# A recurrence and two feed-forward layers in tiles of 480 columns in place of 512

## The edit

The tile is 480 columns wide. The first tile holds what is left, 320 columns, and twelve tiles follow: 13 tiles and 104 steps where there were 12 and 96, and 4992 matmuls where there were 4608. The PSUM tiles keep rows of 512 columns, so that each chunk still begins at a bank; the two last copies out of PSUM name the columns that are used. The SBUF tiles are 480 wide.

```diff
--- before.py
+++ after.py
@@ -9,7 +9,9 @@
 ACT = mybir.ActivationFunctionType
 
 P = 128
-TOK = 512
+TOK = 480
+
+BANK = 512
 GC = 2
 Q_ONE = 1.0 + 1e-6
 
@@ -75,10 +77,10 @@
         carry = coef[:, 10:12]
         q_one = coef[:, 12:13]
 
-        h1 = ctx.enter_context(nc.psum_tensor("h1", [P, GC, TOK], F32))
-        y1 = ctx.enter_context(nc.psum_tensor("y1", [P, KD, TOK], F32))
-        h2 = ctx.enter_context(nc.psum_tensor("h2", [P, GC, TOK], F32))
-        y2 = ctx.enter_context(nc.psum_tensor("y2", [P, KD, TOK], F32))
+        h1 = ctx.enter_context(nc.psum_tensor("h1", [P, GC, BANK], F32))
+        y1 = ctx.enter_context(nc.psum_tensor("y1", [P, KD, BANK], F32))
+        h2 = ctx.enter_context(nc.psum_tensor("h2", [P, GC, BANK], F32))
+        y2 = ctx.enter_context(nc.psum_tensor("y2", [P, KD, BANK], F32))
 
         coef_in, coef_ready = sem("coef_in"), sem("coef_ready")
         f_loaded, x_loaded = [sem(f"f_loaded{k}") for k in range(KD)], sem("x_loaded")
@@ -326,7 +328,7 @@
             def y_copy_last():
                 act.wait_ge(y_half[0], 1)
                 act.wait_ge(y_stored, 16 * (TILES - 1))
-                act.activation(y_sb[:, 0, :], y2[:, 0, :], ACT.Copy).then_inc(y_last[0], 1)
+                act.activation(y_sb[:, 0, :], y2[:, 0, 0:TOK], ACT.Copy).then_inc(y_last[0], 1)
 
             def y_copy(t):
                 act.wait_ge(down2_done, (t + 1) * STEPS)
@@ -528,7 +530,7 @@
                     g2_rest(n - LAG_RELU)
             dve.wait_ge(y_half[1], 1)
             dve.wait_ge(y_stored, 16 * (TILES - 1))
-            nc.vector.tensor_copy(y_sb[:, 1, :], y2[:, 1, :]).then_inc(y_last[1], 1)
+            nc.vector.tensor_copy(y_sb[:, 1, :], y2[:, 1, 0:TOK]).then_inc(y_last[1], 1)
 
         @block.gpsimd
         def _(pool):
```

## What the kernel has to compute

```python
sig = 1.0 / (1.0 + np.exp(-f_logit))
f = lower_bound[None, None, :] + (1.0 - lower_bound[None, None, :]) * sig
i = 1.0 - f
for t in range(S):
    h = f[:, t] * h + i[:, t] * x[:, t]
    y[:, t] = h
...
h = x @ w_in                      # 256 -> 2048
P = a[0] + a[1] * h + a[2] * h2 + a[3] * h3
Q = 1.0 + np.abs(b[0]) * np.abs(h) + np.abs(b[1]) * h2
g = P / (Q + 1e-06)
return (g @ w_out).astype(np.float32)
...
h = x @ w_in                      # the second layer
r = np.maximum(h, 0.0)
g = r * r
return (g @ w_out).astype(np.float32)
```

## Baseline

| | before |
|---|---|
| median time | 1110.44 us |
| profiled execution, its own time | 1110.56 us |
| its span | 1108.7 us |
| PE busy | 1055.2 us, 4608 matmuls |
| DVE busy | 976.0 us |
| ACT busy | 886.4 us |
| granted TensorE clock, mean | 0.984 |
| from 30 to 60 us: PE, DVE busy | 21.87, 28.58 of 30 us |
| from 240 to 330 us: PE, DVE, ACT busy | 90.00, 83.86, 75.21 of 90 us |

### One profiled run, no edit

How to read it: one execution, slowest core, us unless ns; L and a number is a source line. 1 busy time by engine, 2 the same in 40 slices (tenths; PEclk the granted TensorE clock), 3 DMA queues, 4 the chain that set the end, 5 groups by cost and what they waited for, 6 DMA issues and landing times.

```text
span 1108.7 us, 12085 instructions
## 1 busy us (share of the span) xinstructions
PE 1055.2 (95%) x4608; PEld 875.5 (79%) x4608; DVE 976.0 (88%) x818; ACT 886.4 (80%) x894; POOL 246.4 (22%) x108
## 2 busy tenths in 40 slices
PE   3757999999999999999999999999999999999998
PEld 2546887888888888888888888888888888888887
DVE  7997999999999999899899899899999999887722
ACT  6766987878878887888888788888888887878664
POOL 1323341212122221212121222212121222212000
PEclk9888999999999999999999999999999999999999
DMA  9100000000001001001000000000000100000000
GB/s 328 46 19 20 1 19 20 17 10 29 20 9 29 20 10 29 1 20 38 1 20 21 19 20 20 20 20 20 20 20 10 29 20 1 1 20 0 1 20 20
DMA packets 16601, 27.83 MB, mean 25 GB/s; under 512 B 1185, under 2 KB 6049, under 8 KB 16545
## 3 DMA queue, kind: packets, MB, share of 16 engines
q1 hardware_dynamic: 15856, 25.80, 7.3%
q10 hardware_dynamic: 688, 1.28, 0.3%
HBM read 20.84 MB, written 6.23 MB: 24 GB/s over the span
## 4 chain that ended last, share of the span: by engine, by line
PE 85%; DVE 10%; issue 3%; ACT 2%; DMA 0%; POOL 0%; DVEq 0%; ACTq 0%
PE h L221 43%; PE y L221 42%; DVE p_sb L462 2%; DVE lin_sb L459 2%; DVE g_hi L469 1%; DVE q_sb L471 1%; DVE gate_sb L428 1%; DVE p_sb L478 1%; ACT q_sb L364 1%; DVE g_lo L480 0%; DVE relu_sb L475 0%; DVE hid_sb L434 0%; ACT lin_sb L362 0%; DVE x_lo L447 0%; DMA gate_sb<-f_logit_dram 0%
## 5 line engine op out<-in xcount | busy, mean ns | idle before, releaser
L561 POOL TENSOR_TENSOR g_lo<-relu_sb,g_hi 128x1024 fp32r<-128x1024 f32 (+1 forms) x85 | 203.4, 2393 | 708.4 <-ACT q_sb L364 694.1
L221 PE MATMUL h<-x_hi,win_hi 128*128 128x512 f32 (+1 forms) x768 | 301.6, 393 | 32.2 <-DVE x_lo L502 16.1
L221 PE MATMUL y<-g_hi,wout_hi 128*128 128x512 f32 (+1 forms) x768 | 301.2, 392 | 18.2 <-POOL g_lo L554 14.4
L221 PE MATMUL h<-x_lo,win_hi 128*128 128x512 f32 (+1 forms) x768 | 300.3, 391 | 0.0
L221 PE MATMUL h<-x_hi,win_lo 128*128 128x512 f32 (+1 forms) x768 | 300.2, 391 | 0.0
L221 PE MATMUL y<-g_lo,wout_hi 128*128 128x512 f32 (+1 forms) x768 | 300.2, 391 | 0.0
L221 PE MATMUL y<-g_hi,wout_lo 128*128 128x512 f32 (+1 forms) x768 | 299.9, 391 | 0.0
L346 ACT ACTIVATE relu_sb<-h 128x1024 f32<-128x1024 f32 (+1 forms) x96 | 97.8, 1018 | 142.1 <-PE h L221 124.9
L221 PEld LDWEIGHTS h<-x_hi,win_hi 128*128 128x128 f32 x768 | 146.6, 191 | 63.5 <-issue 21.1
L221 PEld LDWEIGHTS y<-g_hi,wout_hi 128*128 128x128 f32 x768 | 145.9, 190 | 50.8 <-issue 16.6
L459 DVE TENSOR_TENSOR lin_sb<-lin_sb,h 128x1024 f32<-128x1024 f32 (+1 forms) x96 | 115.2, 1200 | 70.4 <-ACT q_sb L364 70.3
(11 more groups left out here) (42 smaller groups left out, 957.7 us busy)
## 6 DMA issues: line engine op xcount, KB each, us to landing
gate_sb<-f_logit_dram SPq DMA_DIRECT2D x22, 256.0 KB, 2.6
hid_sb<-x_dram SPq DMA_DIRECT2D x11, 512.0 KB, 3.8
out_dram<-y_sb SPq DMA_DIRECT2D x10, 512.0 KB, 2.8
wout_raw<-moe_w_out_dram SPq DMA_DIRECT2D x8, 512.0 KB, 10.1
win_raw<-moe_w_in_dram SPq DMA_DIRECT2D x6, 512.0 KB, 9.2
win_raw<-moe_w_in_dram ACTq DMA_DIRECT2D x2, 512.0 KB, 6.9
out_dram<-y_sb SPq DMA_DIRECT2D x2, 256.0 KB, 2.0
hid_sb<-x_dram SPq DMA_DIRECT2D x1, 448.0 KB, 7.1
```

What stands on the lines that cost most here:

```text
L221: last = nc.tensor.matmul(dst, w[wi], m[mi], start=start and i == 0, stop=stop and i == 2)
L561: nc.gpsimd.tensor_tensor(lo, act2, hi.bitcast(F32), ALU.subtract).then_inc(g2lo_done, 1)
```

## A guess before measuring

The prediction took TensorE to bound the kernel behind the first tile and VectorE to limit the ramp. It summed 1110.4 + 24 (more matmuls) - 19 (shorter ramp) = 1115 us, between 1107 and 1121.

## Timing with the edit

Change in run time: +2.0%.

The changed kernel takes 1132.82 us (median of 4 runs, 1131.08 to 1133.96) against 1110.5 us before: a ratio of 1.0197 with a 95% interval of 1.0181 to 1.0213. It is 22 us slower, where a loss of 5 was forecast, and lies outside the range.

What follows compares the result with a forecast made beforehand.

Steps and rivals of the forecast that it cites:

- The pitch of the narrower matmul: Twelve full tiles, where TensorE is the limit: 480-column matmuls start every 213 ns against 226.7 at 512, +24 us in all.
- A floor of 203 ns from the weight load, so that 320 columns gain nothing: First tile's matmuls: a weight load of 0.19 us beside each keeps the pitch at 203 ns, at 320 columns as at 448.
- the rival that would bring the time down to 1106 us: Tile 0's second layer: 320-column matmuls at about 147 ns, 168 giving back 9 us; 0.13 was the chance of any faster kernel.
- The ramp shrinks by 19 us up to step 12: Ramp: shorter VectorE operations -13 us, work ahead of the first matmul 3 us, steps up to the twelfth 2 to 3.
- The limit behind the ramp stays with TensorE: Steps behind the ramp: TensorE's last 10.2 us and VectorE's 9.5 us, so TensorE still sets the time.
- Slower, as the steady stretch pays more than the ramp gives: Whole kernel: +24 us where TensorE is the limit against -19 us in the ramp, a little slower; chance of slower 0.67.

## Review

### Why the prediction was wrong

The main cause of the 22 us: a matmul of a full tile costs TensorE 17.2 ns over its columns at 480 columns, and 13.3 ns at 512, on top of there being 384 more of them. The price over the columns is the distance from one start to the next less the columns at 2.4 GHz; a step is one round of the four stages, 48 matmuls. The time for the columns alone is the same in both kernels, 384 x 6080 / 2.4 GHz = 972.8 us. The price over them was 4224 x 13.3 + 384 x 16.2 (tile 0, 448 columns at 202.9 ns) = 62.5 us and became 4608 x 17.2 + 384 x 13.3 = 84.4 us: +21.9 us, for a measured +22.3. What is left of the span, TensorE's waits and its early stretches at a granted clock of 0.5, is 73.4 us before and 73.8 after. By the same prices, an estimate, about 4 of the 21.9 us come from the number of matmuls, 15.4 us from the width (3.33 ns x 4608) and 2.5 us from the rows of 1920 bytes (0.55 ns x 4608).

- **The pitch of the narrower matmul** is the step that failed. The prediction took 213 ns for 480 columns and gave no row for it; that is the price of 512 columns, 13.3 ns, carried over. 217.2 was measured, and 4608 x 4.2 ns = 19.4 us is more than the miss of 18. Three runs show that between 480 and 512 columns the width sets 3.3 ns of it. Streaming 480 of 512 columns in the old kernel gave 216.7 ns; 480 columns in the kernel of 13 tiles with the old row length gave 216.7; and streaming 512 columns in that same kernel, the last 32 of them zeros, gave 226.7, with the old price back. With the old row length alone the changed kernel took 1129.67 us, so the placing of the tiles in SBUF was worth 3 us of 22. The trace of before held a warning: by the 13.3 ns of the full tiles, tile 0's 448 columns should have started every 200 ns, and they took 203. The prediction, which by columns alone had 198 ns, put the rest down to a floor by the weight load.
- **A floor of 203 ns from the weight load, so that 320 columns gain nothing**, was wrong. They start every 146.7 ns, and loads recorded at 0.19 us begin 0.147 us apart. For the 168 matmuls of tile 0's second layer behind the ramp (the first twelve steps) that is 9 us less for TensorE, which the prediction had named as the rival that would bring the time down to 1106 us. It came, and about 6 us of it were kept: between step 12 and step 24, while tile 0 is in layer 2, TensorE's idle time grew from 2.7 to 5.9 us, as VectorE held some of these steps. This error hid a part of the one above. The Trainium skill, "TensorE: Matmul & The Clock Gate", LDWEIGHTS, puts a weight load at its columns over 1.2 GHz, an estimate of 107 ns for 128. The 111.7 ns between matmuls of 128 columns, in a run with a first tile of 128 columns and twelve of 496, agree with that far better than the recorded 0.19 us does; the 213.3 ns between them in the first 48 us of that run do not, and there the measurement decides.
- **The ramp shrinks by 19 us up to step 12** was right in its mechanism: 17.5 us, by VectorE operations that were shorter by 0.27 us where 0.26 was forecast. The eight steps of tile 0 gave 12.4 us (13 forecast), the work ahead of the first step 3.2 (3), the four steps behind tile 0 1.8 (2 to 3).
- **The limit behind the ramp stays with TensorE** was right from step 20 on (193.8 us): TensorE is busy 90.00 of 90 us from 240 to 330 us, VectorE 82.23, 9.5 us a step as forecast. Between step 12 and step 20 the limit changes over.
- **Slower, as the steady stretch pays more than the ramp gives**, was right in its direction. With 213 ns in place of 217.2 the kernel would have taken about 1132.8 - 19.4 = 1113.4 us, beside the forecast's 1115. That is an estimate that counts every full tile's matmul as if TensorE were the limit at it, and its closeness is in part luck, as the wrong floor had hidden 6 us of gain.

What stays open is why the price has levels. 13.3 ns was seen at 320 and 512 columns and 16.7 at 480. 496 columns showed 13.3 in one kernel and 16.7 in another, and in the first it rose from one to the other near the end, right behind a wait of TensorE of 0.80 us. So the width alone does not set the price at every width. That rows of 2080 bytes cost 5.0 ns at 512 columns and rows of 1920 bytes 0.55 at 480, against rows of 2048, is measured, and the reason is not. The Trainium skill, "TensorE: Matmul & The Clock Gate", Back-to-back issue gap, has columns over 2.4 GHz plus 2.5 ns for a matmul by itself and about 131 ns of spacing for streams of loads and matmuls at 512 columns. Neither is the 226.7 ns that 512 columns take here, and the measurement decides.

### What to carry to other kernels

Where TensorE is the limit, the sum to make is the price over the columns, and it has to be measured at the new width. It is no constant that can be moved from 512 to 480 columns: a few nanoseconds a matmul, times thousands, outweighed a ramp that shrank as planned. A first tile of another width in the same trace gives a second point of that price, and a few nanoseconds between two points are a term of the sum and no rounding. Narrower first tiles relieve the engine that limits the ramp, but their columns come back in the stretch that another engine limits.

### What the runs showed of the hardware

- A float32r matmul of 128 x 128 weights, each with its own weight load, starts every 146.7 ns at 320 columns, 202.9 at 448, 216.7 at 480, 220.0 or 223.3 at 496 and 226.7 at 512, at a granted clock of 1.00 and with operands in rows of 2048 bytes (320 columns in rows of 1920, too). 128 columns take 111.7 ns. At a granted clock of 0.50, 320 columns take 266.7 ns (the changed kernel, 57 to 60 us) and 448 columns 373.3 ns (the kernel before, 38 to 42 us), the columns at 1.2 GHz and nothing over them.
- The rows of the eight streamed tiles made 2080 in place of 2048 bytes long, with nothing else changed but the places of the tiles behind them, raised the matmul from 226.7 to 231.7 ns and the kernel from 1111.2 to 1130.3 us. At 480 columns, rows of 1920 bytes cost 218.3 ns in the up stages and 215.8 in the down stages, where rows of 2048 bytes gave 216.7 in both.
- The 496-column matmul changed from 220.0 to 223.3 ns within one execution, right behind a wait of TensorE of 0.80 us, at an unchanged granted clock.
